# Both chunks of the first projection as three rounded products in every fourth slot, with the weight's splits made ahead of the first layer

### Which function is being tuned?

```python
def attention(q, k, v, agents):
    agent_v = softmax(scale * agents @ k.T) @ v
    return softmax(scale * q @ agents.T) @ agent_v

def layer1(x, w_in, w_out, a, b):
    h = x @ w_in
    P = a[0] + a[1] * h + a[2] * h*h + a[3] * h*h*h
    Q = 1.0 + abs(b[0]) * abs(h) + abs(b[1]) * h*h
    g = P / (Q + 1e-06)
    return g @ w_out                     # the first projection

def layer2(x, w_in, w_out, s, b):
    r = maximum(x @ w_in, 0.0)
    return (s * (r * r) + b) @ w_out
```

### What does the change do?

In the slots with buffer 0 of the four (every fourth slot, pairs 0 and 4 of a tile) both chunks of the projection become three rounded products; before, the even chunk was one float32 product. There the negation covers 128x960 values, and both transfers carry 480 KB. This falls to VectorE's turns alone. The splits of the weight, now for the odd chunks and for two even ones, are made ahead of the first layer by ScalarE and GpSimd, the weight's load is issued ahead of the first two loads of queries, and the splits in slots 3 to 5 are gone. `x1` and `y_out` share memory with the first input weight, which is no longer read by then.

```diff
+BOTH = (0,)
+BOTH_STEP = G_BUFS // len(BOTH)
+SINGLES = [b for b in range(G_BUFS) if b not in BOTH]
...
-        x1 = sb("x1", [D, TILE])
+        x1 = w_in1_sb[:, 0:TILE]
...
-        y_out = sb("y_out", [D, 2, TILE])
+        y_out = w_in1_sb[:, TILE:3 * TILE].rearrange("p (r n) -> p r n", r=2)
...
+        def first_chunk(gb):
+            return 0 if gb in BOTH else 1
+
+        def split_bufs(gb):
+
+            if gb in BOTH:
+                return pair_neg[:, BOTH.index(gb)], pair_lo[:, BOTH.index(gb)]
+            return g_neg[:, SINGLES.index(gb)], g_lo[:, SINGLES.index(gb)]
...
@@ sync
             load_v_last()
+            sp.dma_start(wout1_sb[:], w_out1.rearrange("p (c d) -> p c d", c=CHUNKS)).then_inc(wout1_landed, 16)
             load_q(0)
             load_q(1)
-            sp.dma_start(wout1_sb[:], w_out1.rearrange("p (c d) -> p c d", c=CHUNKS)).then_inc(wout1_landed, 16)
...
-                    sp.dma_start(g_lo[:, gb, :].bitcast(F32), ubuf[:, (j - LAG_NEG) % U_BUFS, 1, :]).then_inc(g_copied[gb], 16)
+                    sp.dma_start(low.bitcast(F32), ubuf[:, (j - LAG_NEG) % U_BUFS, first_chunk(gb):2, :]).then_inc(g_copied[gb], 16)
@@ tensor
-                    nc.tensor.matmul(x, wout1_sb[:, 2 * po, :], u[:, 0, :], start=(po == 0), stop=False)
+                    if not (is_split(first, LAG_OUT1) and gb in BOTH):
+                        nc.tensor.matmul(x, wout1_sb[:, 2 * po, :], u[:, 0, :], start=(po == 0), stop=False)
                     if is_split(first, LAG_OUT1):
+                        neg, low = split_bufs(gb)
+                        c1, pe_even = 1 - first_chunk(gb), po // BOTH_STEP
                         pe.wait_ge(*neg_made(tile, j, LAG_OUT1))
-                        nc.tensor.matmul(x, wout1_neg_hi[:, po, :], g_neg[:, gb, :], start=False, stop=False)
-                        nc.tensor.matmul(x, wout1_neg_lo[:, po, :], g_neg[:, gb, :], start=False, stop=False)
+                        if gb in BOTH:
+                            nc.tensor.matmul(x, even_neg_hi[:, pe_even, :], neg[:, 0, :], start=(po == 0), stop=False)
+                            nc.tensor.matmul(x, even_neg_lo[:, pe_even, :], neg[:, 0, :], start=False, stop=False)
+                        nc.tensor.matmul(x, wout1_neg_hi[:, po, :], neg[:, c1, :], start=False, stop=False)
+                        nc.tensor.matmul(x, wout1_neg_lo[:, po, :], neg[:, c1, :], start=False, stop=False)
                         pe.wait_ge(glo_ready[gb], ring_count(tile, j, LAG_OUT1))
-                        nc.tensor.matmul(x, wout1_hi[:, po, :], g_lo[:, gb, :],
+                        if gb in BOTH:
+                            nc.tensor.matmul(x, even_hi[:, pe_even, :], low[:, 0, :], start=False, stop=False)
+                        nc.tensor.matmul(x, wout1_hi[:, po, :], low[:, c1, :],
                                          start=False, stop=(po == PAIRS - 1)).then_inc(out1_done, 1)
@@ scalar
             q_take(1, 0)
+            act.wait_ge(wout1_landed, 16)
+            nc.scalar.activation(wout1_hi[:], wout1_odd, ACT.Copy).then_inc(wout1_hi_ready, 1)
             act.wait_ge(consts_ready, 5)
             act.wait_ge(v_used, VCHUNKS + 1)
             nc.scalar.activation(av_sb[LO_ROW:STACK, :], acc1[LO_ROW:STACK, 0:D], ACT.Copy).then_inc(av_odd, 1)
+            nc.scalar.activation(even_hi[:], wout1_even, ACT.Copy).then_inc(even_hi_ready, 1)
+            act.wait_ge(wout1_hi_ready, 1)
+            nc.scalar.activation(wout1_neg_hi[:], wout1_hi[:].bitcast(F32), ACT.Copy, scale=-1.0).then_inc(wout1_neg_hi_ready, 1)
+            act.wait_ge(even_hi_ready, 1)
+            nc.scalar.activation(even_neg_hi[:], even_hi[:].bitcast(F32), ACT.Copy, scale=-1.0).then_inc(even_neg_hi_ready, 1)
...
-                if first == W1_SPLIT_SLOT:
-                    act.wait_ge(wout1_landed, 16)
-                    nc.scalar.activation(wout1_hi[:], wout1_odd, ACT.Copy).then_inc(wout1_hi_ready, 1)
-                if first == W1_SPLIT_SLOT + 2:
-                    act.wait_ge(wout1_hi_ready, 1)
-                    nc.scalar.activation(wout1_neg_hi[:], wout1_hi[:].bitcast(F32), ACT.Copy, scale=-1.0).then_inc(wout1_neg_hi_ready, 1)
@@ vector
-                    nc.vector.tensor_scalar(g_neg[:, gb, :], ubuf[:, (j - LAG_NEG) % U_BUFS, 1, :], -1.0, None,
+                    neg, low = split_bufs(gb)
+                    nc.vector.tensor_scalar(neg, ubuf[:, (j - LAG_NEG) % U_BUFS, first_chunk(gb):2, :], -1.0, None,
                                             ALU.mult).then_inc(gneg_ready[0], 1)
@@ gpsimd
+            pool.wait_ge(wout1_hi_ready, 1)
+            nc.gpsimd.tensor_tensor(wout1_neg_lo[:], wout1_hi[:].bitcast(F32), wout1_odd, ALU.subtract).then_inc(wout1_neg_lo_ready, 1)
+            pool.wait_ge(even_hi_ready, 1)
+            nc.gpsimd.tensor_tensor(even_neg_lo[:], even_hi[:].bitcast(F32), wout1_even, ALU.subtract).then_inc(even_neg_lo_ready, 1)
...
-                    nc.gpsimd.dma_start(g_lo[:, gb, :].bitcast(F32), g_neg[:, gb, :].bitcast(F32),
+                    nc.gpsimd.dma_start(low.bitcast(F32), neg.bitcast(F32),
                                         accum_op=ALU.add).then_inc(glo_ready[gb], 16)
```

More of the change, by code:

```diff
@@ L76 @@
 PLAIN = 12
-W1_SPLIT_SLOT = 3
 BODY = 2 * PAIRS
@@ L150, in build @@
         wout1_neg_lo = sb("wout1_neg_lo", [128, PAIRS, D], F32R)
-        g_neg = sb("g_neg", [128, G_BUFS, TILE], F32R)
-        g_lo = sb("g_lo", [128, G_BUFS, TILE], F32R)
+        even_hi = sb("even_hi", [128, PAIRS // BOTH_STEP, D], F32R)
+        even_neg_hi = sb("even_neg_hi", [128, PAIRS // BOTH_STEP, D], F32R)
+        even_neg_lo = sb("even_neg_lo", [128, PAIRS // BOTH_STEP, D], F32R)
+        pair_neg = sb("pair_neg", [128, len(BOTH), 2, TILE], F32R)
+        pair_lo = sb("pair_lo", [128, len(BOTH), 2, TILE], F32R)
+        g_neg = sb("g_neg", [128, len(SINGLES), 1, TILE], F32R)
+        g_lo = sb("g_lo", [128, len(SINGLES), 1, TILE], F32R)
         wout2_sb = sb("wout2_sb", [128, CHUNKS, D])
@@ L223, in build @@
         glo_ready = [sem(f"glo_ready{i}") for i in range(G_BUFS)]
+        even_hi_ready, even_neg_hi_ready, even_neg_lo_ready = sem("even_hi_ready"), sem("even_neg_hi_ready"), sem("even_neg_lo_ready")
         wout1_hi_ready, wout1_neg_hi_ready, wout1_neg_lo_ready = sem("wout1_hi_ready"), sem("wout1_neg_hi_ready"), sem("wout1_neg_lo_ready")
@@ L260, in build @@
         wout1_odd = wout1_sb[:].rearrange("p (o two) d -> p o two d", two=2)[:, :, 1, :]
+        wout1_even = wout1_sb[:].rearrange("p (o s two) d -> p o s two d", s=BOTH_STEP, two=2)[:, :, 0, 0, :]
+        def first_chunk(gb):
[4 more added lines that the diff above has]
+            return g_neg[:, SINGLES.index(gb)], g_lo[:, SINGLES.index(gb)]
         def ring_count(tile, j, lag):
@@ L515, in slot @@
                         pe.wait_ge(wout1_neg_lo_ready, 1)
+                        pe.wait_ge(even_hi_ready, 1)
+                        pe.wait_ge(even_neg_hi_ready, 1)
+                        pe.wait_ge(even_neg_lo_ready, 1)
                     if po == 0 and first - LAG_OUT1 >= PAIRS:
@@ L671, in slot @@
                     act.wait_ge(out1_done, at(1 - LAG_OUT1))
+                    if first < BODY:
+                        act.wait_ge(aw_ready, 4)
                     if first >= LAG_OUT1 + PAIRS:
                         act.wait_ge(x1_lo_ready, tile(LAG_OUT1, 0))
-                    nc.scalar.activation(x1[:], acc1[:, 0:TILE], ACT.Copy).then_inc(x1_ready, 1)
+                    nc.scalar.activation(x1, acc1[:, 0:TILE], ACT.Copy).then_inc(x1_ready, 1)
                     nc.scalar.activation(x1_hi[:, par, :], acc1[:, 0:TILE], ACT.Copy).then_inc(x1_hi_ready, 1)
@@ L681, in slot @@
                         act.wait_ge(out1_done, at(1 - LAG_NEG - G_BUFS))
-                    nc.scalar.activation(g_neg[:, (j - LAG_NEG) % G_BUFS, :], ubuf[:, (j - LAG_NEG) % U_BUFS, 1, :], ACT.Copy,
+                    neg, low = split_bufs((j - LAG_NEG) % G_BUFS)
+                    nc.scalar.activation(neg, ubuf[:, (j - LAG_NEG) % U_BUFS, 1:2, :], ACT.Copy,
                                          scale=-1.0).then_inc(gneg_ready[1], 1)
@@ L944, in slot @@
                     pool.wait_ge(x1_hi_ready, tile(LAG_OUT1, 1))
-                    nc.gpsimd.tensor_tensor(x1_lo[:, par, :], x1[:], x1_hi[:, par, :].bitcast(F32), ALU.subtract).then_inc(x1_lo_ready, 1)
+                    nc.gpsimd.tensor_tensor(x1_lo[:, par, :], x1, x1_hi[:, par, :].bitcast(F32), ALU.subtract).then_inc(x1_lo_ready, 1)
             run_slots(pool, slot)
```

### What did one profiled run look like?

How to read it: one execution, slowest core, us unless ns; L and a number is a source line. 1 busy time by engine, 2 the same in 40 slices (tenths; PEclk the granted TensorE clock), 3 DMA queues, 4 the chain that set the end, 5 groups by cost and what they waited for, 6 DMA issues and landing times.

```text
span 1198.0 us, 16181 instructions
## 1 busy us (share of the span) xinstructions
PE 1181.8 (99%) x4621; PEld 806.9 (67%) x4621; DVE 1061.4 (89%) x1130; ACT 1081.6 (90%) x1325; POOL 656.7 (55%) x497
## 2 busy tenths in 40 slices
PE   8899999999999999999999999999999999999998
PEld 3776666666666666666666666666666666666665
DVE  3799999999999999999999999999999999999940
ACT  4599999999999999999999999999999999999963
POOL 0031566556656656665664665566566566556565
PEclk9989999999999999999999999999999999999999
DMA  8930334434334434334434344343344344344430
GB/s 324 353 98 10 91 94 96 108 94 104 91 98 107 93 95 107 90 98 102 101 93 101 96 98 98 99 107 90 98 103 93 99 100 97 98 98 102 96 83 16
DMA packets 65347, 126.51 MB, mean 106 GB/s; under 512 B 7400, under 2 KB 61480, under 8 KB 63400
## 3 DMA queue, kind: packets, MB, share of 16 engines
q0 software_dynamic: 28224, 48.18, 23.7%
q1 hardware_dynamic: 37096, 78.00, 17.2%
HBM read 23.42 MB, written 6.39 MB: 25 GB/s over the span
## 4 chain that ended last, share of the span: by engine, by line
PE 91%; ACT 3%; DMA 2%; DVE 2%; issue 1%; SPq 0%; DVEq 0%; ACTq 0%
PE acc L582 28%; PE acc L519 13%; PE hid L554 8%; PE hid L555 8%; PE hid L556 8%; PE hid L500 7%; PE hid L501 7%; PE acc L525 4%; PE acc L523 4%; PE acc L522 4%; DMA work<-kT 1%; DMA w_in_sb<-w_in 1%; PE hid L395 1%; ACT work L661 1%; DVE work L856 1%
## 5 line engine op out<-in xcount | busy, mean ns | idle before, releaser
L918 POOL TENSOR_TENSOR work<-work 128x960 f32<-128x960 f32 x208 | 371.0, 1783 | 291.4 <-DVE g_neg L835 154.7
L582 PE MATMUL acc<-work,wout_sb 128*128 128x480 f32 x832 | 368.3, 565 | 0.0
L842 DVE TENSOR_TENSOR work<-work,hid 128x960 f32<-128x960 f32 x208 | 239.2, 1150 | 35.5 <-ACT work L665 32.6
L874 DVE SCALAR_TENSOR_TENSOR work<-work,coef 128x960 f32<-128x960 f32 x208 | 253.1, 1217 | 18.4 <-ACT work L695 18.4
L856 DVE SCALAR_TENSOR_TENSOR work<-work,coef_den 128x960 f32<-128x960 f32 x208 | 260.3, 1251 | 0.0
L847 DVE SCALAR_TENSOR_TENSOR work<-work,coef,hid 128x960 f32<-128x960 f32 x208 | 252.5, 1214 | 6.5
L692 ACT ACTIVATE work<-hid 128x960 f32<-128x960 f32 x208 | 205.2, 986 | 44.3 <-PE hid L556 44.2
L935 POOL DMA_DIRECT2D g_lo<-g_neg x196 | 172.2, 878 | 130.3 <-DMA g_lo<-work 113.5
L500 PE MATMUL hid<-q_att,aw_hi 113*128 113x480 f32 x416 | 224.4, 540 | 2.8 <-DVE work L847 2.7
L582 PEld LDWEIGHTS acc<-work,wout_sb 128*128 128x128 f32 x832 | 157.0, 189 | 102.2 <-issue 89.0
L665 ACT ACTIVATE work<-hid,coef 128x960 f32<-128x960 f32 x208 | 224.8, 1081 | 0.0
(11 more groups left out here) (109 smaller groups left out, 1168.9 us busy)
## 6 DMA issues: line engine op xcount, KB each, us to landing
g_lo<-work SPq DMA_DIRECT2D x196, 240.0 KB, 2.2
g_lo<-g_neg POOLq DMA_DIRECT2D x196, 240.0 KB, 3.3
outT<-y_out SPq DMA_DIRECT2D x26, 240.0 KB, 2.0
work<-v SPq DMA_DIRECT2D x6, 1024.0 KB, 9.3
work<-qT SPq DMA_DIRECT2D x12, 480.0 KB, 3.8
work<-kT SPq DMA_DIRECT2D x5, 1024.0 KB, 7.5
w_in_sb<-w_in SPq DMA_DIRECT2D x2, 1024.0 KB, 15.1
wout_sb<-w_out SPq DMA_DIRECT2D x2, 1024.0 KB, 12.7
```

The costliest lines, as they stand in the source:

```text
L582: mm = nc.tensor.matmul(acc2[:, 0:TILE], wout2_sb[:, 2 * po + c, :], rbuf[:, (j - LAG_OUT2) % R_BUFS, c, :], start=(po == 0 and c == 0), s ...
L842: nc.vector.tensor_tensor(u, u, h, ALU.mult).then_inc(v_ready, 1)
L874: nc.vector.scalar_tensor_tensor(out=u, in0=u, scalar=A0, in1=q, op0=ALU.add, op1=ALU.mult).then_inc(g_ready, 1)
L918: nc.gpsimd.tensor_tensor(r, r, r, ALU.mult).then_inc(sq_ready, 1)
```

### What were the times without the change?

| what | value |
|---|---|
| time, median of 3 runs | 1197.91 us (1197.84 to 1199.59) |
| profiled execution, its own time | 1199.84 us |
| its span | 1198.0 us, granted TensorE clock 0.994 |
| TensorE matmul busy | 1181.8 us (99%) |
| VectorE busy | 1061.4 us (89%) |
| ScalarE busy | 1081.6 us (90%) |
| GpSimd busy | 656.7 us (55%) |
| software queue (accumulating transfers) | 28224 packets, 48.18 MB, 23.7% of 16 engines' span |
| hardware queue (all others) | 37096 packets, 78.00 MB, 17.2% |
| all transfers, second fortieth of the span | 353 GB/s |

### Did it help?

Change in run time: +0.15%.

The changed kernel took 1199.96 us (median of 20 runs, 1197.63 to 1202.84) against 1198.59 us before (20 runs, 1195.92 to 1201.43): ratio 1.0015, 95% interval 1.0008 to 1.0022. It is slower by 0.15%. The forecast was 1193.0 us (the sum in it gives 1192.4).

A forecast was written before the change was run, and what follows sets the result against it. The prediction took TensorE, busy 99% of the span in the steady part, as the bound. It summed 1197.9 - 8 (shorter products) + 2.5 (start-up) = 1192.4 us, and put down 1193.0 us, range 1190 to 1209.

The forecast's parts named there:

- Three rounded products instead of a float32 one win 8 us: On TensorE, each of the 49 changed slots loses about 0.16 to 0.18 us, 8 us in all, on the path.
- The start-up costs 2.5 us: At start-up, ScalarE's first weight split waits for a 1 MB load ahead of its agent-sum copy: 2.5 us lost.
- Copy and accumulation just fit into the room: In the tightest changed slot, copy (about 0.6 us) and accumulation (about 1.4 us) more nearly fill the room before the product.
- The other side: TensorE stalls once a tile: Doubled transfers land about 0.8 us late once a tile; 25 TensorE stalls, 20 us, time 1213 us; slower given 0.34.

### Why was the prediction wrong?

**The main cause.** The accumulating transfer of the changed slots carries 480 KB and lands in 4.4 us instead of 3.3. It uses up the room between its own remainder's landing and its product, and the plain copy of the slot right behind it takes 3.4 us instead of 2.2 (medians), so that GpSimd, in order, issues that slot's transfer late as well. TensorE's pauses that come of this are 8.3 us in the profiled execution, about as much as its shorter products gain. With this one transfer back at 240 KB and all else as changed (so the even chunk's remainder is left out), the kernel took 1191.86 us, against 1198.71 before and 1199.96 for the change, and the copies took 2.2 us again.

**"Three rounded products instead of a float32 one win 8 us": right.** An undisturbed pair of tiles, with four of the 49 changed slots, went from 84.95 to 84.3 us, and with both transfers of the changed slots at 240 KB the kernel was 7.8 us faster than before.

**"The start-up costs 2.5 us": too much.** The start-up part alone measured 1199.49 against 1198.71 us, a ratio of 1.0009 (0.9999 to 1.0019). In the trace VectorE's product of the first slot is 1.35 us late and that of the second 0.37, because ScalarE's 0.86 us of waiting for the second layer's weight takes up most of it. The forecast has that wait nowhere in its sum and carried the first delay through to the end.

**"Copy and accumulation just fit into the room": the step that failed.** The durations were near: the copy took 0.6 us more as forecast, the accumulation 1.1 where 1.4 were put down. In an undisturbed changed slot they do fit, with 0.51 us left of 2.66. But the forecast took the tightest changed slot of one undisturbed tile for all, and put the cost to every other slot at nothing. In the slot right behind a changed one the copy took 3.4 us in the median and up to 5.3 (2.2 before), and the time from issue to product fell from 6.3 us to 4.8 or 5.0 (medians over the middle of the loop); five of the seven late remainders are there. And a chain that just fits has no cost only where every transfer is on time: the kernel before had a late issue too (at 443.68 us, with nothing lost behind it) and absorbed it in its room. After the change five tiles of the loop took about 1 us more in the profiled execution, and the last three distances between tile ends were 2.06 us longer in sum.

**"The other side: TensorE stalls once a tile": the right kind of loss, but rarer.** The forecast's worst case was 25 stalls of 0.8 us, 20 us in all. The trace has seven late remainders that cost 4.7 us. Another 3.6 us go by a longer way that the forecast did not have: GpSimd, in order, waits for a slow copy, its next operations move onto one of VectorE's (a negation took 2.4 us instead of 0.6), and TensorE waits some ten us later for the attention weights. These shares are read from one execution; no run separates them. With the first projection five slots behind instead of four (and the second layer one slot later), which gives the product some 5 us more, the change was 5.5 us faster than the kernel before with that lag (1197.1 against 1202.6 us): most of the loss is the room, and about 2 us stay open.

**VectorE's longer negation is not the cause.** With the transfers short and the negation long the gain is there (1190.87 us, 7.8 us faster than before). With the negation short and the transfers long it is not (1204.67 us), but there other VectorE operations were stretched, so this second run proves less.

### What carries over to other kernels?

Before work moves off the bounding engine onto a longer side chain, measure the room at that chain's end (issue, landing, use) for every slot of a period, those behind the lengthened one included, and look how late transfers of the trace already come. Here a chain that fitted by half a microsecond was paid for at the late ones, and a longer transfer made the next slot's copy late. Look also at what stands behind the longer wait on the same in-order engine, since it moves onto whatever runs beside it. Two things brought room back: with the slowest transfer at half its length (and its work left out) 6.9 us were won against the kernel before; one slot more of lag won 5.5 us against a kernel with the same lag, but the lag itself cost 4.0, so that some 1.5 us were left.

### What did the runs show of the hardware?

An operation of VectorE can stand still while GpSimd works: the 128x480 negation took 2.40 us beside two GpSimd operations from 450.78 to 452.77 us, 0.60 at the same place before, and 0.41 in the median. The seven VectorE operations of the changed kernel's trace after 130 us that took over 0.7 us longer than the median of their kind were this negation or operations with both inputs in SBUF; those that read PSUM kept their 1.1 to 1.2 us beside GpSimd's work. The Trainium skill's page "SBUF — State Buffer", section "Who interferes with whom", states that a VectorE instruction in a two-port mode contends with GpSimd, where the one that issues first holds the shared ports for its whole length and the other blocks, and that one with two SBUF inputs contends with a GpSimd instruction that reads SBUF. This trace agrees as to which operations were stretched (the negation to 2.40 us, one with two SBUF inputs from 1.21 to 3.46); it does not show the mode in which the negation ran.

An accumulating transfer within SBUF costs about twice as much per byte as a plain one: 240 KB more took 1.1 to 1.2 us (3.2 or 3.3 to 4.4), for a plain copy 0.6 (2.2 to 2.8). And it slows the plain copies that the sync queue issues beside it: in the slot right behind a changed one the 240 KB copy took 3.4 us in the median, at most 5.3, with the accumulation at 480 KB, and 2.2, at most 2.9, with it at 240 KB.
